# Spread fetches, three gate buffers, high parts first, a new ramp and a new end of the router in a one-core attention and two-layer kernel

## What was changed

It does these things together. The first head's high and low parts are made by ScalarE and VectorE from loads placed directly, where they were moved by DMA; GpSimd makes the low parts of the second. The first head's work is put in an order of its own (`first_scores`), and ScalarE copies its cap. GpSimd's split waits for the cap of an earlier head. The logits of the last head are taken partly by VectorE from the head before it, and partly by TensorE from the unnormalised output (`last_head`); its rows are scaled by ScalarE. Fetches go two to a chunk for expert 1, then one to an expert. The gate products are put ahead of the first block's turn, and the first products of each block and tile take all high parts first. The last layer has three places for g and a lag of four steps.

```diff
-        LAG = 3
+        LAG = 4
+        GATES = 3
...
+            if n == 1:
+                return ps_w[j % 2]
...
+            sp.wait_ge(cen_loaded, 32)
             load_kq(1)
-            move(0)
...
+                    pool.wait_ge(cap_in, m - 2)
...
+            pool.wait_ge(hi_first, 1)
+            nc.gpsimd.tensor_tensor(k0[1][0:D, :], zkq[1][0:D, :], k1[1][0:D, :].bitcast(F32), ALU.subtract)
+            nc.gpsimd.tensor_tensor(q0[1][D:2 * D, :], zkq[1][D:2 * D, :], k1[1][D:2 * D, :].bitcast(F32),
+                                    ALU.subtract).then_inc(lo_first, 1)
+            pool.wait_ge(lo_first, 2)
...
-            pool.wait_ge(x_ready, NH)
-            low_chunk(1, 1, 1)
...
-                for c in range(2 if q == 1 else 0, CHUNKS):
+                for c in range(1 if q == 1 else 0, CHUNKS):
                     low_chunk(q, q % 2, c)
                     if q == 1:
+                        fetch(min(2, FETCHED - k))
+                    elif c == 0 and k < SLOTS:
                         fetch(1)
+                    elif c == KC:
+                        landed(k)
                 if q == 1:
-                    fetch(FETCHED - k)
                     landed(k)
-                if q == 2:
-                    fetch(SLOTS - k)
-                    landed(k)
-                    pool.sem_inc(slot_ready, 2)
+            assert k == SLOTS
+            pool.sem_inc(slot_ready, 2)
...
+                if s in (1, 3, 5):
+                    low_chunk(E + 1, 1, KC + 1 + s // 2)
...
+            act.dma_start(stage[0:D, STAGES - 1, 0:S], qk[0][D:2 * D, :]).then_inc(zero_loaded, 16)
+            act.dma_start(stage[D:2 * D, STAGES - 1, 0:S], qk[0][0:D, :]).then_inc(zero_loaded, 16)
...
+            act.wait_ge(kq_loaded[0], 16)
+            nc.scalar.copy(k1[0][:], zkq[0][:]).then_inc(zero_hi, 1)
+            act.wait_ge(zero_loaded, 32)
+            nc.scalar.copy(q0[0][0:D, :], stage[0:D, STAGES - 1, 0:S]).then_inc(zero_hi, 1)
+            nc.scalar.copy(k0[0][D:2 * D, :], stage[D:2 * D, STAGES - 1, 0:S]).then_inc(zero_hi, 1)
+            nc.scalar.copy(q1[0][0:D, :], stage[0:D, STAGES - 1, 0:S]).then_inc(zero_hi, 1)
+            act.wait_ge(kq_loaded[1], 16)
+            nc.scalar.copy(k1[1][:], zkq[1][:]).then_inc(hi_first, 1)
...
+                if h == NH - 1:
+                    nc.scalar.copy(o_sb[:, 0:HALF], ps_o[0:D + 1, 0, 0:HALF]).then_inc(o_saved, 1)
+                    nc.scalar.copy(o_sb[:, HALF:S], ps_o[0:D + 1, 1, 0:HALF]).then_inc(half_saved, 1)
+                    return
...
+                    act.wait_ge(cap_full, 1)
+                    nc.scalar.copy(q1[0][D:D + C, :].rearrange("p (a c) -> p a c", a=2),
+                                   ps_w[0][0:C, :, 0:HALF]).then_inc(cap_in, 1)
+                    exps(i, range(1))
...
-            x_turned_in(NH // 2 - 1)
+
+            act.wait_ge(lg_shift, B)
+            nc.scalar.activation(lg_exp[:], lg_exp[:], ACT.Exp).then_inc(lg_exped, 1)
+            act.wait_ge(norm_chain, 4 * NH)
+            act.wait_ge(out_taken, NH)
+            for t in range(T):
+                ins = nc.scalar.mul(x[:, (B - 1) * T + t, DM - D:DM], fix[:, t, :], rden[:, t:t + 1])
+            ins.then_inc(x_ready, 1)
...
+                if s >= GATES:
+                    old = s - GATES
+                    if old % FC2 == FC2 - 1:
+                        act.wait_ge(acc_full, old // FC2 * TT + TT)
                     else:
-                        act.wait_ge(g_used, s - 1 - (s - 2) // FC2)
-                nc.scalar.copy(g_hi[s % 2][:], t_g[:]).then_inc(gh_made, 1)
+                        act.wait_ge(g_used, old + 1 - old // FC2)
+                nc.scalar.copy(g_hi[s % GATES][:], t_g[:]).then_inc(gh_made, 1)
...
+            dve.wait_ge(zero_hi, 1)
+            nc.vector.tensor_tensor(q0[0][D:2 * D, :], zkq[0][D:2 * D, :], k1[0][D:2 * D, :].bitcast(F32),
+                                    ALU.subtract).then_inc(zero_lo, 1)
+            nc.vector.tensor_tensor(k0[0][0:D, :], zkq[0][0:D, :], k1[0][0:D, :].bitcast(F32),
+                                    ALU.subtract).then_inc(lo_first, 1)
...
+            def head_logits():
+
+                mine = lg[:, (B - 1) * T:B * T, :]
+                dve.wait_ge(x_ready, NH - 1)
+                dve.wait_ge(fix_made, 3)
+                for k in range(3):
+                    ts = slice(k * (T // 3), (k + 1) * (T // 3))
+                    if k:
+                        dve.wait_ge(head_lg, 2 * k)
+                    nc.vector.tensor_tensor(
+                        x_w[:], x[:, (B - 1) * T + ts.start:(B - 1) * T + ts.stop, DM - 2 * D:DM - D]
+                        .unsqueeze(2).to_broadcast([P, T // 3, E, D]),
+                        wxt[:, 0, :, :].unsqueeze(1).to_broadcast([P, T // 3, E, D]),
+                        ALU.mult).then_inc(head_lg, 1)
+                    dve.wait_ge(head_lg, 2 * k + 1)
+                    nc.vector.reduce_sum(lg_part[:, ts, :], x_w[:], AX.X).then_inc(head_lg, 1)
+                dve.wait_ge(head_lg, 6)
+                dve.wait_ge(lg_taken, NH // 2 - 1)
+                nc.vector.tensor_tensor(mine, mine, lg_part[:], ALU.add).then_inc(lg_taken, 1)
+
+            def last_fix():
+
+                em, vs = empty[(NH - 1) % 2], ps_w[1][:, 1, 0:D]
+                nc.vector.tensor_scalar(den[:], em[:], float(S), 1e-9, ALU.mult, ALU.add).then_inc(norm_chain, 1)
+                dve.wait_ge(vs_full, 1)
+                dve.wait_ge(x_ready, NH - 1)
+                dve.wait_ge(router_consts, 1)
+                nc.vector.tensor_tensor(fix[:], last(em[:], D), mid(vs, T), ALU.mult).then_inc(norm_chain, 1)
+                nc.vector.tensor_tensor(x_w[:, 0, :, :], mid(vs, E), wxt[:, 1, :, :],
+                                        ALU.mult).then_inc(fix_made, 1)
+                dve.wait_ge(fix_made, 1)
+                nc.vector.reduce_sum(v_logit[:], x_w[:, 0, :, :], AX.X).then_inc(fix_made, 1)
+                dve.wait_ge(fix_made, 2)
+                nc.vector.tensor_tensor(lg_fix[:], last(em[:], E), mid(v_logit[:], T), ALU.mult).then_inc(fix_made, 1)
+
+            def last_logits():
+
+                part = ps_s[:, 0, 0:T * (E + 1)].rearrange("p (t e) -> p t e", e=E + 1)
+                mine = lg[:, (B - 1) * T:B * T, :]
+                dve.wait_ge(lg_full, NH // 2)
+                dve.wait_ge(norm_chain, 4 * NH - 2)
+                dve.wait_ge(x_ready, NH - 1)
+                nc.vector.tensor_tensor(den2[:], den[:], part[:, :, E], ALU.add).then_inc(norm_chain, 1)
+                dve.wait_ge(fix_made, 3)
+                nc.vector.tensor_tensor(lg_raw[:], part[:, :, 0:E], lg_fix[:], ALU.add).then_inc(fix_made, 1)
+                dve.wait_ge(norm_chain, 4 * NH - 1)
+                nc.vector.reciprocal(rden[:], den2[:]).then_inc(norm_chain, 1)
+                dve.wait_ge(fix_made, 4)
+                dve.wait_ge(norm_chain, 4 * NH)
+                nc.vector.tensor_tensor(lg_part[:], lg_raw[:], last(rden[:], E), ALU.mult).then_inc(fix_made, 1)
+                dve.wait_ge(fix_made, 5)
+                dve.wait_ge(lg_taken, NH // 2)
+                nc.vector.tensor_tensor(mine, mine, lg_part[:], ALU.add).then_inc(lg_taken, 1)
+
+            def last_rows():
+
+                ot = ps_w[1][:, 0, 0:T * (D + 2)].rearrange("p (t d) -> p t d", t=T)
+                dve.wait_ge(out_full, NH)
+                nc.vector.tensor_tensor(fix[:], ot[:, :, 0:D], fix[:], ALU.add).then_inc(out_taken, 1)
...
+            def first_scores():
+
+                cap_turn(0)
+                keep_busy(6, ps_w[1][:, 1, :])
+                scores(0, 0)
+                mask_turn(1)
+                scores(0, 1)
+                pe.wait_ge(qmask_in, 2)
+                pe.wait_ge(kmask_in, 2)
+                maxima(1, 0)
+                maxima(1, 1)
+                products(0, 0)
+                scores(0, 2)
+                pe.wait_ge(max_taken, T + 1)
+                maxima(1, 2)
+                products(0, 1)
+                scores(0, 3)
+                pe.wait_ge(max_taken, T + 2)
+                similarities(2)
+                products(0, 2)
+                pe.wait_ge(sim_taken, 3)
+                maxima(1, 3)
+                scores(0, 4)
+                pe.wait_ge(max_taken, T + 3)
+                maxima(1, 4)
+                products(0, 3)
+                pe.wait_ge(max_taken, T + 4)
+                maxima(1, 5)
+                scores(0, 5)
+                products(0, 4)
+
+            def last_head():
+
+                products(NH - 1, T - 1)
+                keep_busy(5, ps_s[:, 1, :])
+                pe.wait_ge(wa_loaded, 16)
+                pe.wait_ge(o_saved, NH)
+                for t in range(T):
+                    if t == T // 2:
+                        pe.wait_ge(half_saved, 1)
+                    ins = nc.tensor.matmul(ps_s[:, 0, t * (E + 1):(t + 1) * (E + 1)], o_sb[:, t * P:(t + 1) * P],
```

(122 more changed lines are left out.)

96 lines of the change are left out of this document (45 added, 51 removed).

## The computation

```python
# attention: B=2, H=8, S=768, D=64; 16 clusters a head; 16 heads in all
q_assign = argmax(q_n @ c_n.T); k_assign = argmax(k_n @ c_n.T)   # q_n, k_n, c_n: rows over their norms
scores = where(q_assign[:, None] == k_assign[None, :], q @ k.T / sqrt(D), -1e9)
x = softmax(scores) @ v                                          # 1536 rows of 512
# routed layer: 8 experts, the best one of each token
logits = x @ w_gate; e = argmax(logits); gate = softmax(logits)[e]
x = gate * (maximum(x @ w1[e], 0) @ w2[e])                       # 512 -> 1024 -> 512
# last layer
h = x @ w_in; g = h * tanh(log1p(exp(minimum(h, 20))))           # 512 -> 2048
out = g @ w_out                                                  # h itself stands for log1p(..) over 20
```

## Where the time went without the edit

| what | value |
|---|---|
| median of 3 runs | 845.7 us |
| the profiled execution: time, span | 847.29 us, 845.5 us |
| TensorE busy, share of the span | 807.7 us, 96% |
| VectorE, GpSimd, ScalarE busy | 571.4, 400.6, 334.3 us |
| mean granted TensorE clock | 0.985 of full |
| granted clock in 330 to 345, in 380 to 420, in 558 to 560 us | 0.82, 0.91, 0.54 |
| first similarities, first scores of head 0 | start at 13.28, 32.62 us |
| first up product of expert 0 | starts at 343.83 us |

### Profiler output for the unedited kernel

One profiled execution on the slowest core, in us unless ns is written; L12 is line 12 of the kernel. 1 busy time (PEld: TensorE's weight loads), 2 busy tenths in 40 slices (PEclk: granted clock), 3 DMA queues, 4 the chain that ended last, 5 costly groups with the idle time before them and its releaser, 6 DMA issues. The chain is left out here.

```text
span 845.5 us, 12262 instructions
## 1 busy us (share of the span) xinstructions
PE 807.7 (96%) x4223; PEld 661.3 (78%) x4224; DVE 571.4 (68%) x1051; ACT 334.3 (40%) x499; POOL 400.6 (47%) x297
## 2 busy tenths in 40 slices
PE   5999999999999999999799999988999999999995
PEld 5777777777767767788688888877998998998994
DVE  4676667777786635454345445569888888888984
ACT  1133444343333333112344333064554555554552
POOL 1433466555560003967999788174223322422323
PEclk9999999999999999899899999999999999999999
DMA  6322344332321022767688676370000000100100
GB/s 162 95 56 75 89 125 142 88 100 81 103 63 37 18 101 71 224 219 247 199 256 263 210 243 210 111 251 0 2 1 13 26 1 1 38 1 1 38 2 37
DMA packets 51424, 84.61 MB, mean 100 GB/s; under 512 B 17008, under 2 KB 23152, under 8 KB 51376
## 3 DMA queue, kind: packets, MB, share of 16 engines
q1 hardware_dynamic: 33200, 37.26, 15.1%
q10 hardware_dynamic: 15696, 38.61, 14.5%
q0 software_dynamic: 2480, 8.13, 3.0%
HBM read 59.59 MB, written 10.49 MB: 83 GB/s over the span
## 5 line engine op out<-in xcount | busy, mean ns | idle before, releaser
L583 POOL TENSOR_TENSOR w_lo<-stage,w_hi 128x1024 fp32r<-128x1024 f32 x72 | 171.0, 2417 | 70.5 <-ACT w_hi L749 32.4
L638 POOL TENSOR_TENSOR g_lo<-t_g,g_hi 128x384 fp32r<-128x384 f32 x64 | 69.2, 1081 | 185.8 <-ACT g_hi L789 185.8
L1223 PE MATMUL ps_o<-probs,v 128*65 128x384 f32 x384 | 140.7, 489 | 0.0
L749 ACT CAST w_hi<-stage 128x1024 fp32r<-128x1024 f32 x70 | 72.7, 1048 | 158.0 <-POOL w_lo L583 81.4
L690 ACT ACTIVATE probs<-ps_s 128x768 f32<-128x768 f32 x96 | 77.9, 811 | 129.5 <-PE ps_s L1212 129.5
L899 DVE TENSOR_REDUCE row_max<-ps_w 128x1 f32<-128x768 f32 x92 | 86.6, 954 | 47.6 <-PE ps_w L1270 47.2
L1506 PE MATMUL ps_in<-x_hi,w_hi 128*128 128x384 f32 x256 | 86.8, 339 | 2.7 <-DVE x_lo L1122 2.7
L1506 PE MATMUL ps_in<-x_lo,w_hi 128*128 128x384 f32 x256 | 86.7, 339 | 0.0
L1506 PE MATMUL ps_in<-x_hi,w_lo 128*128 128x384 f32 x256 | 86.7, 339 | 0.0
L1523 PE MATMUL ps_acc<-w_hi,g_hi 128*128 128x512 f32 x192 | 77.4, 403 | 6.0 <-ACT g_hi L789 3.1
L1223 PEld LDWEIGHTS ps_o<-probs,v 128*65 128x65 f32 x384 | 50.3, 137 | 38.9 <-issue 36.0
(11 more groups left out here) (216 smaller groups left out, 1721.9 us busy)
## 6 DMA issues: line engine op xcount, KB each, us to landing
stage<-in_moe_w_dram ACTq DMA_DIRECT2D x56, 512.0 KB, 4.3
zkq<-in_kq_dram SPq DMA_DIRECT2D x16, 384.0 KB, 3.3
q<-k SPq DMA_DIRECT2D x32, 192.0 KB, 3.3
x_in<-xb SPq DMA_DIRECT2D x17, 256.0 KB, 4.4
y_rows<-y_sb SPq DMA_DIRECT2D x16, 256.5 KB, 4.2
stage<-in_moe_w_dram SPq DMA_DIRECT2D x8, 512.0 KB, 4.6
stage<-in_moe_w_in_dram ACTq DMA_DIRECT2D x8, 512.0 KB, 4.5
stage<-in_moe_w_out_dram ACTq DMA_DIRECT2D x8, 512.0 KB, 4.3
```

What stands on the lines that cost most here:

```text
L583: nc.gpsimd.tensor_tensor(w_lo[par][:, c, :], stage[:, c % STAGES, :], w_hi[par][:, c, :].bitcast(F32), ALU.subtract).then_inc(w_ready, 1)
L638: nc.gpsimd.tensor_tensor(g_lo[s % 2][:], t_g[:], g_hi[s % 2][:].bitcast(F32), ALU.subtract).then_inc(g_ready, 1)
L749: nc.scalar.copy(w_hi[par][:, c, :], stage[:, c % STAGES, :]).then_inc(w_hi_done, 1)
L1223: ins = nc.tensor.matmul(ps_o[0:D + 1, a, 0:HALF], v1[h % 3][:, j, 0:D + 1], probs[j % 2][:, a * HALF:(a + 1) * HALF], start=(j == 0), sto ...
```

## Timing with the edit

The edit saved 2.4% of the run time.

The changed kernel takes 825.36 us (median of 4 runs, 824.31 to 827.68), the kernel before 846.3 us in the same comparison. The ratio is 0.976, 95% interval 0.9732 to 0.9788: 20.9 us less. The profiled execution took 826.0 us with a span of 823.2 us, 22.3 us less than the span of before. The changed kernel was timed in this comparison only, and in the later ones the kernel before took 845.83, 845.57 and 845.13 us: so a difference of 1 us between the changed kernel and one of the experiments is not told from none by the times.

The account below looks back on a forecast made before the run. TensorE was taken as the bound, busy for 807.7 of 845.5 us. Gains of 6 + 4.5 + 4 + 4.5 = 19 us, less 2 us, gave 828.5 us, range 821 to 836.

Parts of the forecast that it names:

- Spread fetches: Expert 3's first up product: its 4.5 us wait for GpSimd's low part goes, with 1.5 us of half-rate matmuls: 6 us.
- The end of the router: Last head's transposes to first logit maximum: 4 us saved; moved gate products and first up, less new fillers: 0.5 us net.
- The ramp: Start of kernel: direct loads bring first similarities from 13.3 to about 10.3 us, 3 us; first head's closer order, 1 us.
- The last layer: Waits at its first product and three downs: high parts first give 2 us, lag of four with three gates 2.5 us.
- I take 2 us off for gains that meet the next wait.: Whole kernel: 2 us deducted from the 19 us sum of gains, for gains lost at the next wait.
- The forecast way to a slower kernel: First heads and router: gaps leave TensorE at half rate for some 40 us, costing 20 us, ending at about 849 us.

## Afterwards

### Why the prediction was right

The forecast was 828.5 us with a range of 821 to 836, and 825.36 us was measured, 20.9 us under the kernel before. Direction, size and places of the gains were right. Several terms were mis-sized: the lower clock behind the wait for GpSimd and the longer lag of the last layer were put too low, the end of the router and the high parts first too high. That the total lies only 3.1 us off is in part luck, as these errors offset each other. (845.7 us less the forecast 17 us is 828.7, not 828.5 us; nothing hangs on it.)

**The main cause.** The largest part is GpSimd's order of work. Before, it issued two runs of five fetches and waited for each to land, from 361.39 to 372.54 us and from 391.62 to 403.15 us; TensorE then waited 4.5 us for expert 3's low parts, and ran at a granted clock of 0.74 for the next 12 us. With the fetches spread, and nothing else changed, the kernel took 835.0 us for 845.83, and the experts' stage 201.4 us for 208.5. With all the other parts of the change and the old runs of fetches it took 835.07 us for the changed kernel's 825.36, and the stage 210.5 us for 201.5. So the placing of the fetches is worth 7 to 9 us in the stage where it acts. The medians give 10.8 and 9.7 us; in the profiled execution behind the first figure, 2.2 of 10.7 us were won before the first fetch, in a ramp with the same code that happened to run faster. The other parts together, with the fetches in runs, are worth the other half: 845.83 to 835.07 us.

**Spread fetches, forecast 6 us.** The wait vanished as forecast and did not move to expert 1 (a wait of 1.3 us came at expert 2). The term that was wrong is the price of the lower clock, put at 1.5 us: 11.44 us of work at 0.74 lose 3.0 us (0.26 x 11.44), and with the 4.5 us of the wait that is 7.5 us, for 7.1 us measured in the stage. The margin was also larger than thought: the forecast had the fourth low part of expert 3 ready at about 402 us and asked for at about 404; with the fetches spread alone it was ready at about 398 us (390.87 us and three chunks of 2.36 us) and TensorE asked at 405.86. The forecast had counted one run of fetches, and two went.

**The end of the router, forecast 4 us and 0.5 us.** The step "from the transposes to the first maximum saves 4 us" was right: 3.8 us at the maximum, measured against a kernel that had only the old way to the logits. The step that the time follows was not: that kernel took 827.6 us, 2.2 us more than the changed one, and its first fetch came only 2.75 us later. In the changed kernel the last head's rows are scaled by ScalarE after the exponential, stored at 323.18 us, and GpSimd's fetch at 329.22 us waits for that store, while the slots had been ready at 328.16; the old way needs 0.3 us from the slots to the fetch, so the store costs 0.8 us. The other 0.5 us, for the gate products in the wait for the fetch and the first products by high parts, was right. In the profiled executions the time from first fetch to first up product fell by 1.8 us, from 7.58 us (336.25 to 343.83) to 5.74 us (329.22 to 334.96), but most of that is the clock: the gate products took 2.73 us in the one and 1.52 us in the other. In an execution of the kernel before with one more wait of GpSimd in the ramp, the old order had gate products of 1.49 us, and the time was 6.02 us; in one of the changed kernel with a lag of three in the last layer, the new order had them at 2.73 us, and the time was 6.91 us. At like clock the new order gives 0.3 to 0.7 us. For the same reason the router's stage, 4.6 us shorter in the profiled pair, is 3.1 us (22.7 to 19.6) or 3.5 us (24.2 to 20.7) shorter at like clock, and the 4.5 us that was forecast is 1.0 to 1.4 us too much.

**The ramp, forecast 3 us and 1 us.** In the profiled pair the first similarities start 4.45 us earlier (8.83 for 13.28), the first scores 5.8 us and the last products of attention 4.2 us. Over all profiled executions with the old and the new ramp these last come 1.9 to 5.5 us earlier, so the 4 us is neither confirmed nor refuted. Between the scores and the last products the changed order has eight new waits for row maxima, 6.5 us, where the kernel before had 2.9 us of fillers and 2.1 us of waits on masks and the cap. The new waits come from one comparison of VectorE that takes 2.1 us in place of 0.35, since GpSimd's long steps fall on it. They are the price of GpSimd's new wait for the cap, which no term of the forecast had. It seems worth having: without it the kernel took 827.68 us and attention 2.1 us more, since the collisions then fall on the cap and the masks. There it waits 5.9 us more, about what it saves in the eight places, but the clock is 0.93 around the first ones, for 1.00. The ramp was not undone by itself, so its share of the time is read from traces, not measured.

**The last layer, forecast 2 us for high parts first and 2.5 us for the lag.** Both sizes were wrong, one each way. A lag of three with two places costs 3.9 us (829.27 us): five waits on g's high part, 3.4 us, 1.5 us on its low part in the drain and 1.4 us on saved rows, where the forecast had counted only three waits on the high part. High parts first is worth 0.5 us or nothing by the times (825.87 us without it) and 1.0 us by the span: the first wait shrinks from 2.7 to 1.7 us and the clock stays up, but with the slow start TensorE hardly waits for g's high parts (0.2 us for 1.1). The forecast took the whole 2 us off idle time, part of which the waits on g fill anyway. Together, the passage to the last layer and the layer became 6.5 us shorter in the profiled pair, and 5.1 us against the execution with the fetches spread alone, for 4.5 us forecast.

**"I take 2 us off for gains that meet the next wait."** Such losses exist (the store of the rows, 0.8 us; the waits for row maxima), but the terms that were too small outweigh them: without the 2 us the sum was 19 us, and 20.9 us was measured.

**The forecast way to a slower kernel,** 40 us more at half rate, did not happen as a whole: the mean granted clock rose from 0.985 to 0.995. A small piece of it did: from 18 to 22 us the profiled execution ran at 0.69, and the first scores came at 26.8 us, where two other executions with the same ramp kept 1.00 and had them at 25.6 us.

### What to carry to other kernels

A run of small jobs on a side engine is paid where the main engine next asks for that engine's product. Compare when each product is ready with when it is asked for, and put the small jobs one by one between products that have slack. A gain made earlier is otherwise partly eaten there: with GpSimd held still while VectorE made the first cap, the profiled execution had its first up product 3.7 us earlier (1.3 us of it by that edit at most) and then 2.2 us more of waiting, and the kernel took 845.17 us for 845.57.

A wait of 3 to 5 us on TensorE costs more than its length. Price the stretch behind it as its busy time times what its granted clock lacks to 1.00: 3.0 us behind the wait of 4.5 us.

Before you credit a shorter stage to your change, see whether the same instructions in it took the same time. The same gate products took 2.73 us in one execution of the old order and 1.49 us in another, and that difference is most of what the router seemed to gain behind its first fetch.

When two parts of a change fill the same idle time, taking one out of the finished kernel shows only what it adds to the other.

### What the runs showed of the hardware

**GpSimd blocks VectorE for whole instructions.** Three small steps for the cap take 3.1 us beside GpSimd and 0.6 us without, with one more wait of GpSimd as the only edit. A VectorE comparison of 128x192 takes 0.35 us in its neighbours, and has a median of 2.08 us over its twelve instances from 60 to 300 us of the changed kernel. One of these, and GpSimd's step beside it:

```profile
125.76 2.10 DVE L938 TENSOR_TENSOR sim_eq<-sim,sim_mx 128x192 f32<-128x192 f32 x1
127.90 0.36 DVE L940 TENSOR_TENSOR sim_id<-sim_eq,iota 128x192 f32<-128x192 f32 x1
```

```profile
125.28 2.38 POOL L567 TENSOR_TENSOR w_lo<-stage,w_hi 128x1024 fp32r<-128x1024 f32 x1
```

It ends at 127.86 us, 0.2 us after GpSimd's step at 127.66. The Trainium skill, "SBUF — State Buffer", section "Who interferes with whom", says that a VectorE instruction with two inputs in SBUF and a GpSimd instruction that reads SBUF exclude each other for the whole instruction, and that the one that begins first wins. By that the trace agrees, and a row maximum beside it, read from PSUM, keeps its 0.95 us.

**The clock fell behind a wait of 2.7 us in three executions of four, and behind one of 1.7 us in none of five.** All are at the first product of the last layer. Where it waited 2.7 us, the granted clock of the 4 us from its start on was 0.62 in the kernel before, 0.62 in that kernel with one more wait of GpSimd in the ramp, 0.60 in the changed kernel with the low parts of x awaited first, and 1.00 in the kernel before with the fetches spread alone. Where it waited 1.7 us, in the changed kernel and four of its variants, it was 1.00 each time. What decides in the four stays open.

**In the first 20 us the granted clock can read 1.00 where products run slowly.** It does so in the kernel before and in the one with the fetches spread alone, while the same 24 fillers took 4.28 us in the one and 2.84 us in the other. There the durations have to be read.
